# Chunked attention ahead of two feed-forward networks: three attention visits per tile in place of four, in halves of a freed bank

## What was changed

The relu result moves into the low half of its ring slot (`hid_raw`), so that it no longer holds `tmp0`, which becomes the second buffer of turned probabilities. Attention uses halves of three banks: the odd bank of the hidden blocks, once its relu is taken, and the two of attention. A tile has visits behind places 11, 17 and 23: weigh 0, weigh 1, score 2; then weigh 2, score 3; then score 0 of the next tile, weigh 3, score 1 of the next tile. The first tile also scores units 0 and 1 behind place 3. Inside visits A and C TensorE waits for an own product group ahead of the third group. q and k rotate through three buffers each. The cutting of 13 weight halves moves from VectorE to GpSimd. The number of products stays.

```diff
-    FIRST, PERIOD = 0, 6
-    TURN_QK, SCORE, WEIGH, NORMALIZE, TURN_PROBS = range(5)
-    AFTER = {TURN_QK: 0, SCORE: 2, WEIGH: 8, NORMALIZE: 2, TURN_PROBS: 3}
-    LAST_VISIT = FIRST + PERIOD * (UNITS - 1) + AFTER[WEIGH]
-
-    def behind(place, first, last):
-
-        def runs(c, part):
-            if c == 0 and part != WEIGH:
-                return first and part != TURN_QK
-            return c < UNITS or part != WEIGH and not last
-
-        parts = (TURN_QK, WEIGH, SCORE, NORMALIZE, TURN_PROBS) if place == LAST_VISIT else (TURN_QK, SCORE, WEIGH, NORMALIZE, TURN_PROBS)
-        return [(c, part) for part in parts for c in range(UNITS + 1)
-                if runs(c, part) and FIRST + PERIOD * c + AFTER[part] == place]
+
+
+    VISIT_FIRST, VISIT_A, VISIT_B, VISIT_C = 3, 11, 17, 23
+    TURN_QK, SHIFT, CUT_X, NORMALIZE, TURN_PROBS = range(5)
+    STEPS_LATE = {VISIT_A: [(CUT_X, 0), (CUT_X, 1), (SHIFT, 2)], 13: [(NORMALIZE, 2)], 14: [(TURN_PROBS, 2)],
+                  VISIT_B: [(CUT_X, 2), (SHIFT, 3)], 18: [(TURN_QK, 4)], 19: [(NORMALIZE, 3), (TURN_PROBS, 3)], 20: [(TURN_QK, 5)],
+                  VISIT_C: [(CUT_X, 3), (SHIFT, 4)], 25: [(NORMALIZE, 4)], 26: [(TURN_PROBS, 4)], 28: [(SHIFT, 5)]}
+    STEPS = {1: [(NORMALIZE, 1)], 2: [(TURN_PROBS, 1)], 5: [(TURN_QK, 2)], 7: [(TURN_QK, 3)], **STEPS_LATE}
+    STEPS_FIRST = {0: [(TURN_QK, 1)], VISIT_FIRST: [(SHIFT, 0)], 5: [(NORMALIZE, 0)], 6: [(TURN_PROBS, 0)], 7: [(SHIFT, 1)],
+                   8: [(NORMALIZE, 1)], 9: [(TURN_PROBS, 1), (TURN_QK, 2)], 12: [(TURN_QK, 3)], **STEPS_LATE}
+
+    def steps(place, first, last):
+        table = STEPS_FIRST if first else STEPS
+        return [(part, c) for part, c in table.get(place, []) if c < UNITS or not last]
...
+        hid_raw = place("hid_raw", [P, RING1, 2, COLS], F32, at)
...
+        hb_ab = ctx.enter_context(nc.psum_tensor("hb_ab", [P, 4, COLS], F32))
+        hb = [hb_ab[:, i, :] for i in range(2)]
+        ab_all = hb_ab[:, 2:4, :]
         acc = [acc_all[:, i, :] for i in range(4)]
         ab = [ab_all[:, i, :] for i in range(2)]
 
         HALF = COLS // 2
         two_banks = lambda a: a.rearrange("p b (g k) -> p b g k", k=CHUNK)
         scored = ab_all[:, :, 0:HALF]
-        weighed = ab_all[:, :, HALF:COLS]
+
+        halves = hb_ab[:, :, :].rearrange("p b (h n) -> p (b h) n", h=2)
+        assert VISIT_A // 2 % 2 == VISIT_C // 2 % 2 == 1
+        UPPER, LOWER, LEFT, RIGHT = halves[:, 2:5:2, :], halves[:, 3:7:3, :], halves[:, 4:7:2, :], halves[:, 5:8:2, :]
+        SCORED = {2: RIGHT, 3: RIGHT, 4: UPPER, 5: RIGHT}
+        WEIGHED = {0: UPPER, 1: LOWER, 2: LEFT, 3: LOWER}
+        scored_at = lambda c, first: LEFT if first and c == 0 else SCORED[c if c > 1 else c + UNITS]
...
+        q_buffers, k_buffers = (qn[:, 0, :], qn[:, 1, :], qt[:, :]), (kn[:, 0, :], kn[:, 1, :], kt[:, :])
+
+        def buffers_of(tile, c):
+            loaded, turned = ((0, 2), (1, 0), (1, 2), (0, 1))[c % UNITS]
+            odd = (tile + c // UNITS) % 2
+            swap = (0, 1, 2) if odd else (0, 2, 1)
+            return swap[loaded], swap[turned]
+
+        pt_by = (pt, tmp0)
...
+            def load_qk(n, place, tile, c):
+                if c == 1:
+                    sp.wait_ge(scores, n - 2)
+                elif c == 3:
+                    sp.wait_ge(scores, n - 1)
+                else:
+                    sp.wait_ge(qk_turned, 2 * n)
+                buffer, _ = buffers_of(tile, c)
...
+            def serve(n, tile, here, after):
+
+                load_qk(n + 3, here, tile, 3)
+                load_v(n + 1, here, 1)
+                if after != "none":
+                    load_qk(n + UNITS, after, tile + 1, 0)
+                load_v(n + 2, here, 2)
+                load_v(n + 3, here, 3)
+                if after != "none":
+                    load_qk(n + UNITS + 1, after, tile + 1, 1)
+                    load_v(n + UNITS, after, 0)
+                    load_qk(n + UNITS + 2, after, tile + 1, 2)
...
+            def cut_w1(m):
+                i = W1_CUTS[m]
+                pool.wait_ge(w1_lo, m)
+                pool.wait_ge(w1_hi, m + 1)
+                nc.gpsimd.tensor_tensor(w1[i // 2][:, i % 2, 1, :], w1_from(i), f32(w1[i // 2][:, i % 2, 0, :]),
+                                        ALU.subtract).then_inc(w1_lo, 1)
+
+            load_w1(W1_LOADS[UNITS])
+            for i in range(UNITS + 1, 2 * G1):
                 pool.wait_ge(w1_loaded[i - 2], 16)
                 if W1_LOADS[i] == F1 - 1:
                     pool.wait_ge(h_psum, LAG)
-                    pool.wait_ge(w1_lo, w1_cut(0))
                 load_w1(W1_LOADS[i])
+                if i % 2 == 0:
+                    cut_w1(i - 3)
+                    cut_w1(i - 2)
+            for m in range(2 * G1 - 3, 2 * G1):
+                cut_w1(m)
...
+            def before_visit(t, place, last):
+                n = UNITS * (t + 1)
+                if place == VISIT_FIRST:
+                    pe.wait_ge(qk_turned, 2 * (n + 2))
+                    pe.wait_ge(x_lo, n)
+                elif place == VISIT_A:
+                    pe.wait_ge(h_relu, F1 * t + place // 2 + 5)
+                    pe.wait_ge(pt_ready, n + 2)
+                    pe.wait_ge(v_loaded[0], loads(V_UNIT, n, 0))
+                    pe.wait_ge(v_loaded[1], loads(V_UNIT, n + 1, 1))
+                    pe.wait_ge(qk_turned, 2 * (n + 3))
+                    pe.wait_ge(x_lo, n)
+                elif place == VISIT_B:
+                    pe.wait_ge(pt_ready, n + 3)
+                    pe.wait_ge(v_loaded[0], loads(V_UNIT, n + 2, 2))
+                    pe.wait_ge(qk_turned, 2 * (n + 4))
+                    pe.wait_ge(x_lo, n + 2)
+                elif place == VISIT_C:
+                    pe.wait_ge(h_relu, F1 * t + place // 2 + 5)
+                    pe.wait_ge(pt_ready, n + 4)
+                    pe.wait_ge(v_loaded[1], loads(V_UNIT, n + 3, 3))
+                    pe.wait_ge(x_lo, n + 3)
+                    if not last:
+                        pe.wait_ge(qk_turned, 2 * (n + 6))
+
+            def visit(t, tile, place, first, last):
+                n = UNITS * (t + 1)
+                if place == VISIT_FIRST and first:
+                    score(n, tile, 0, True)
+                    score(n + 1, tile, 1)
+                elif place == VISIT_A:
+                    weigh(n, 0)
+                    weigh(n + 1, 1)
+                    pe.wait_ge(attn, n + 1)
+                    pe.sem_inc(upper_written, 1)
+                    score(n + 2, tile, 2)
+                elif place == VISIT_B:
+                    weigh(n + 2, 2)
+                    score(n + 3, tile, 3)
+                elif place == VISIT_C:
+                    if not last:
+                        score(n + 4, tile, 4)
+                    weigh(n + 3, 3)
+                    if not last:
+                        pe.wait_ge(scores, n + 5)
+                        pe.sem_inc(upper_written, 1)
+                        score(n + 5, tile, 5)
...
+                if more and f == VISIT_A // 2 + 4:
+                    pe.wait_ge(x_lo, UNITS * (t + 1) + 2)
+                elif more and f == VISIT_C // 2 + 4:
+                    pe.wait_ge(x_lo, UNITS * (t + 2))
+                    if not last:
+                        pe.wait_ge(sm_shift, UNITS * (t + 2) + 1)
...
-            def evac_x(n, b, c, stores):
+            def evac_x(n, b, c, stores, last):
                 act.wait_ge(attn, n + 1)
                 if c == 0:
                     act.wait_ge(mid_stored[b], 16 * stores + 16)
-                if c < UNITS - 1:
-                    act.wait_ge(sm_shift, n + 2)
-                nc.scalar.activation(tokens(x[:, b, 0, c, :]), two_banks(weighed), ACT.Copy).then_inc(x_hi, 1)
+                    act.wait_ge(scores, n + 3)
+                elif c == 1:
+                    act.wait_ge(x_lo, n)
+                elif c == 2:
+                    act.wait_ge(scores, n + 2)
+                elif not last:
+                    act.wait_ge(scores, n + 3)
+                nc.scalar.activation(tokens(x[:, b, 0, c, :]), two_banks(WEIGHED[c]), ACT.Copy).then_inc(x_hi, 1)
 
             def relu_square(t, f):
+                relu = hid_raw[:, f % RING1, 1, :]
                 act.wait_ge(h_psum, F1 * t + f + 1)
-                act.wait_ge(h_sq, F1 * t + f + 1)
-                nc.scalar.activation(tmp0[:, :], hb[f % 2][:, :], ACT.Relu).then_inc(h_relu, 1)
+                act.wait_ge(y_step, F1 * t + f + 1)
+                nc.scalar.activation(relu, hb[f % 2][:, :], ACT.Relu).then_inc(h_relu, 1)
                 act.wait_ge(h_relu, F1 * t + f + 3)
                 act.wait_ge(h_lo, F1 * t + f + 1)
-                nc.scalar.activation(tmp1[:, :], tmp0[:, :], ACT.Square).then_inc(h_sq, 1)
+                nc.scalar.activation(tmp1[:, :], relu, ACT.Square).then_inc(h_sq, 1)
                 act.wait_ge(h_sq, F1 * t + f + 2)
-                act.wait_ge(y_step, F1 * t + f + 1)
```

(109 more changed lines are left out.)

2 lines of the change are left out of this document (removed).

## What the kernel has to compute

```python
def _attn_ref(q, k, v):                       # (8, 8, 576, 64)
    ...                                       # chunks of 64 rows attend to themselves alone
    scores = scale * np.matmul(q_c, k_c.transpose(0, 1, 2, 4, 3))
    scores = scores - np.max(scores, axis=-1, keepdims=True)
    attn = np.exp(scores)
    attn = attn / (np.sum(attn, axis=-1, keepdims=True) + 1e-09)
    out = np.matmul(attn, v_c)
...
x = attn_out                                  # 4608 tokens x 512
x = np.maximum(x @ w_in, 0.0) ** 2 @ w_out    # hidden 2048
g = x @ w_gate                                # hidden 1536
return (g / (1.0 + np.exp(-g)) * (x @ w_val)) @ w_out2
```

## Baseline

| What | Value |
|---|---|
| Time, median of 3 runs (lowest, highest) | 1670.63 us (1670.58, 1671.69) |
| The profiled execution | 1671.82 us, span 1670.2 us |
| TensorE busy | 1660.9 us, 99% of the span, 9421 products |
| VectorE, ScalarE, GpSimd busy | 869.2, 541.0, 415.1 us |
| TensorE's share of the chain that ended last | 99% |
| TensorE clock granted (mean share of full) | 1.0 |
| VectorE: shift of one unit (two instructions), turn of q and k | 1.4 us, 1.3 us |
| VectorE: normalize, from sum to scaled probabilities | 1.8 to 2.1 us |
| VectorE: turn of one unit's probabilities (eight instructions) | 3.58 us |
| ScalarE: relu, square, high part | 0.60, 0.63, 0.63 us |

### Profiler output for the unedited kernel

The page is one execution under the profiler, slowest core; times in us unless marked ns, Lnnn a source line. Parts: engine busy times, 40 slices in busy tenths (PEclk is TensorE's granted clock), DMA queues, the critical chain, the costliest instruction groups (busy, mean ns, idle before and its releaser), DMA issues.

```text
span 1670.2 us, 25834 instructions
## 1 busy us (share of the span) xinstructions
PE 1660.9 (99%) x9421; PEld 1366.8 (82%) x9421; DVE 869.2 (52%) x1376; ACT 541.0 (32%) x866; POOL 415.1 (25%) x687
## 2 busy tenths in 40 slices
PE   8999999999999999999999999999999999999999
PEld 6888888888888888888888888888888888888887
DVE  6773646364554635351224455565556555565552
ACT  6543333333333333333332221242213222232112
POOL 3136677766766610000500010011001010000000
PEclk9999999999999999999999999999999999999999
DMA  8633534443444422104134655526552565426521
GB/s 205 162 66 113 119 111 101 114 115 108 115 128 101 105 58 48 48 14 168 59 101 127 192 169 156 151 88 192 155 153 83 171 180 154 126 77 178 156 70 51
DMA packets 257373, 199.99 MB, mean 120 GB/s; under 512 B 192096, under 2 KB 192096, under 8 KB 255200
## 3 DMA queue, kind: packets, MB, share of 16 engines
q1 hardware_dynamic: 236576, 132.17, 31.0%
q0 software_dynamic: 17408, 57.17, 10.5%
q10 hardware_dynamic: 3264, 8.91, 1.4%
HBM read 155.19 MB, written 42.99 MB: 119 GB/s over the span
## 4 chain that ended last, share of the span: by engine, by line
PE 99%; DVE 0%; ACT 0%; issue 0%; POOL 0%; DVEq 0%; ACTq 0%
PE acc L555 42%; PE hb L555 39%; PE ab L555 16%; PE ab L573 1%; PE ab L594 1%; PE hb L661 0%; PE hb L705 0%; PE acc L696 0%; PE acc L583 0%; PE ab L684 0%; ACT x_raw L906 0%; DVE x L1146 0%; PE acc L668 0%; ACT kt L902 0%; POOL tmp L432 0%
## 5 line engine op out<-in xcount | busy, mean ns | idle before, releaser
L555 PE MATMUL acc<-hid,w 128*128 128x512 f32 x1728 | 419.5, 392 | 0.0
L555 PE MATMUL hb<-x,w 128*128 128x512 f32 x1719 | 413.7, 389 | 0.7 <-DVE x L1146 0.7
L555 PEld LDWEIGHTS hb<-x,w 128*128 128x128 f32 x1719 | 322.0, 188 | 69.3 <-issue 2.3
L555 PEld LDWEIGHTS acc<-hid,w 128*128 128x128 f32 x1728 | 321.6, 188 | 68.8 <-issue 0.8
L1110 DVE TENSOR_TENSOR hid<-tmp,hid 128x512 fp32r<-128x512 f32 x144 | 110.7, 769 | 377.9 <-ACT hid L855 377.0
L555 PE MATMUL acc<-w,hid 128*128 128x512 f32 x1296 | 303.7, 389 | 0.0
L555 PEld LDWEIGHTS acc<-w,hid 128*128 128x128 f32 x1296 | 243.2, 188 | 50.5
L555 PE MATMUL hb<-xc,w_slot 128*128 128x512 f32 x1008 | 246.2, 389 | 0.0
L555 PE MATMUL ab<-xc,w_slot 128*128 128x512 f32 x1008 | 246.0, 389 | 0.0
L555 PEld LDWEIGHTS hb<-xc,w_slot 128*128 128x128 f32 x1008 | 189.1, 188 | 39.5 <-issue 0.2
L555 PEld LDWEIGHTS ab<-xc,w_slot 128*128 128x128 f32 x1008 | 189.2, 188 | 39.3
(11 more groups left out here) (129 smaller groups left out, 1347.0 us busy)
## 6 DMA issues: line engine op xcount, KB each, us to landing
w_slot<-sums SPq DMA_DIRECT2D x384, 256.0 KB, 2.9
sums<-cut_out POOLq DMA_DIRECT2D x96, 256.0 KB, 3.0
vn<-in_v SPq DMA_DIRECT2D x136, 64.0 KB, 2.7
mid<-y_raw ACTq DMA_DIRECT2D x8, 1024.0 KB, 4.0
b_raw<-mid POOLq DMA_DIRECT2D x4, 2048.0 KB, 8.7
out<-y_out POOLq DMA_DIRECT2D x64, 128.0 KB, 2.8
qn<-in_q SPq DMA_DIRECT2D x112, 64.0 KB
kn<-in_k SPq DMA_DIRECT2D x112, 64.0 KB
```

The source lines that it names most:

```text
L555: mm = nc.tensor.matmul(dst, stat[a], mov[b], start=first and i == 0, stop=last and i == 2, skip_group_check=more)
```

## Measured

About level: a run takes 0.36% more time than it did.

The changed kernel takes 1677.63 us (median of 6 runs, 1676.58 to 1681.10) against 1671.51 us for the kernel before in its 6 runs. The ratio is 1.0036, with a 95% interval of 1.0026 to 1.0046: 6.1 us slower. The forecast was 1671.6 us with a range up to 1675.5 us.

The account below looks back on a forecast made before the run. TensorE, busy for 99% of the span, was taken to bound the kernel. Terms of -2.4 us for visits removed, +0.8 for waits inside visits and +2.6 for one first-tile wait gave +1.0 us: 1671.6 us, between 1668.8 and 1675.5.

Parts of the forecast that it names:

- The saving of a visit: In each of 8 tiles that carry attention, one visit fewer saves TensorE 0.30 us of switching, 2.4 us off.
- The waits inside the visits: Two TensorE waits inside visits of each tile, guessed at 0.05 us each: 16 x 0.05 = 0.8 us back.
- The late serial chain of VectorE ahead of the first tile's visit A: VectorE's ordered steps end near 65.0 us, TensorE arrives near 62.5 us: one wait of 2.6 us.
- whether they would be in time: The weight cuts moved to GpSimd should just be in time; no time was added for them.
- slow rival of 1679 us: Middle tiles: GpSimd's traffic eats VectorE's 1 us in hand, 0.5 us in each of sixteen visits; slower by over 0.2%: 0.20.

## Review

### Why the prediction was wrong

The change makes the kernel 6.1 us slower because TensorE, which sets the time, waits twice in the first tile, ahead of the first two visits (A and B, behind places 11 and 17), and runs at half clock for about 4.5 us behind the first wait. Against the same places in a middle tile, the first visit costs 6.8 us more and the second 1.9 us, 8.7 us in all. A kernel that keeps the three visits per tile and takes these two waits away (the repaired kernel: weights cut on VectorE again, the first tile's softmax steps earlier, v loaded ahead of q and k) took 1668.81 us. That is 3.3 us less than the kernel before beside it, where the changed kernel took 6.1 us more than the one beside it. So the loss is in the two waits, and the visits do save somewhat more than was forecast.

The forecast was +1.0 us: -2.4 for the visits, +0.8 for waits inside them, +2.6 for a late first tile. It had the direction right. The term that failed is the last one: the first tile cost 8.7 us and not 2.6. What the 2.6 us lacked is 2.15 us from stretched VectorE instructions, 2.15 us from the clock and 1.9 us from the second visit. Point by point:

- **The saving of a visit: right.** 0.30 us per tile was forecast for switching to the small products and back, 2.4 us in all. A tile's period fell from 92.32 to 91.98 us, 0.34 us, or 2.7 us over eight tiles. The repaired kernel is 3.3 us faster than the one before; no run takes the other 0.6 us apart.
- **The waits inside the visits, 0.8 us: wrong, but small.** They were a guess of 0.05 us each. In a middle tile the third group of a visit starts 0.46 us behind the second, no later than groups follow one another without such a wait (0.51 us), and the period fell by more than the 0.30 us of a visit's switching.
- **The late serial chain of VectorE ahead of the first tile's visit A, 2.6 us: right as far as it went.** With GpSimd only filling in a constant in place of the weights' low parts, TensorE waited 2.48 us. There TensorE arrived at 61.9 us and the chain ended at 64.1 us, where the forecast had 62.5 and 65.0 us; it had both too late, by 0.6 and 0.9 us, which nearly cancels in the wait.
- **The step that failed first: VectorE's instructions were taken at their old lengths, although the change puts weight subtractions on GpSimd beside them.** A VectorE multiply of 0.69 us took 2.85 us beside a GpSimd subtraction of 2.40 us. That made the wait 4.63 us instead of 2.48. The prediction named GpSimd's traffic as a danger for the middle tiles alone, where no wait appeared, and asked of the weight cuts only whether they would be in time. Its slow rival of 1679 us lies near the measured 1677.63, but by that mechanism of the middle tiles, which did not occur. That shifting the cuts is not the whole cause is shown by putting them back alone: TensorE still waited 3.41 us and the kernel took 1675.20 us, 3.1 us above the kernel before, since the cuts then lengthen VectorE's chain themselves.
- **Left out: what follows a wait.** Behind the wait of 4.63 us the granted clock was 0.50, the lower level of 1.2 GHz, until about 71 us. Place 11 and its visit lost 11.15 - 4.37 - 4.63 = 2.15 us by it. The two levels, 1.2 and 2.4 GHz, are those of the Trainium skill, "TensorE: Matmul & The Clock Gate", Part 1; the granted clocks of 0.50 and 1.00 agree.
- **Left out: the wait ahead of the first tile's visit B.** The sum looked at VectorE's work alone. v of unit 2 stood in SyncE's queue behind a load of q and k that waits for VectorE's turn of unit 3, at place 12 of the first tile, and was issued at 83.0 us. With v ahead in the queue it was issued at 69.0 us, the wait of 1.61 us vanished, and the kernel took 1675.46 us.

The sum as it should have been: -3.3 us for the visits, as the repaired kernel shows it, + 6.8 + 1.9 = +5.4 us, beside 5.2 us between the two profiled spans and 6.1 us between the medians.

The causes do not add up one by one. Against the kernel before beside each, the changed kernel is 6.1 us slower. It is 3.9 us slower with GpSimd filling in a constant, 3.4 with the softmax earlier, 3.3 with v loaded first and 3.1 with the cuts back on VectorE. The intervals of these ratios overlap or touch that of the changed kernel, so the size of each single repair is uncertain; what each does to the waits is read from its trace. The earlier softmax alone left the wait at 4.26 us, because more of VectorE's work then ran beside GpSimd's subtractions. Each single repair left TensorE at least one of its waits; only together do they get the chain and the load ahead of the visits.

### What to carry to other kernels

When work moves from one engine to another, work out again the length of every instruction that will run beside it, not only whether the moved work comes in time; VectorE instructions with two SBUF inputs and GpSimd subtractions are such a pair. A change that merges several small stops into fewer large ones gives each stop more preconditions: check the first round, where the pipeline is not yet full, and follow each precondition through its DMA queue as well, where a load can stand behind another one that waits. Where TensorE sets the time, count a wait of several microseconds with the half clock behind it, here 4.63 us of waiting and 2.15 us more.

### What the runs showed of the hardware

- The blocking by GpSimd depends on the pair of instructions. The subtraction of two SBUF operands stretched VectorE's multiply (2.85 us for 0.69), but not the instructions whose large operand lies in the banks (0.69 us both). A filling of 0.96 us, which reads nothing, did not stretch the multiply beside it (0.69 us).
- A small instruction was held as well. VectorE's scaling of the sums, which has one SBUF input and takes 0.17 us alone, took 1.66 us beside a GpSimd subtraction in the changed kernel. In the kernel with the constant filled in, the softmax earlier and v loaded first it took 2.14 us and ended with a filling. It had begun 1.1 us ahead of that filling, while GpSimd was issuing DMAs, and a row of 0.17 us in the kernel with the earlier softmax stood beside such issuing at full speed; what held it first is open:

```profile
43.92 2.14 DVE L1165 TENSOR_SCALAR total<-total 128x8 f32<-128x8 f32 x1
```

- Which instruction begins first does not settle every row either. With the softmax steps earlier, the multiply of 3.89 us began at 43.53 us, 0.9 us ahead of the subtraction at 44.45 us; alone it would have ended before that. It was held all the same, and the runs do not show why.
- Two waits of the same 4.63 us did not meet the clock alike. In the changed kernel the clock fell during the wait (0.78 over it, 0.50 behind it); in the kernel with v loaded first it was 1.00 over the whole wait and 0.57 over the 4.0 us behind it. A wait of 1.61 us and one of 2.48 us left the clock at 1.00, one of 2.75 us was followed by 0.83 and 0.68, and waits of 3.41 to 4.63 us by 0.50 to 0.57. How the clock decides is left open by these runs. The rows of the kernel with the constant filled in, the 2.48 us wait and what followed it, then what followed the wait of 2.75 us (stretch in us, its length, PE busy (products), granted clock, DMA share, GB/s):

```profile
61.90:64.40 2.50, 0.02 (x2) 1.00 0.83 261
64.40:66.80 2.40, 2.40 (x99) 1.00 0.07 24
...
85.50:87.80 2.30, 2.30 (x68) 0.83 0.41 91
87.80:91.90 4.10, 4.10 (x17) 0.68 0.60 97
```

- What the clock takes differs from run to run of one kernel. With the constant filled in, three runs had a mean granted clock of 1.000 and took 1672.67 to 1673.63 us; six had 0.997 or 0.998 and took 1675.87 to 1678.36 us. The repaired kernel, without the waits, had 1.000 in all ten runs, which lie between 1667.51 and 1669.73 us.
